# Final stage: where the last batch's first two tiles are transposed

### What does this kernel compute?

```python
theta = x @ w_theta
cos_t, sin_t = (np.cos(theta), np.sin(theta))
zr = x * cos_t
zi = x * sin_t
yr = np.einsum('ts,bsd->btd', w_tok_r, zr)
yi = np.einsum('ts,bsd->btd', w_tok_i, zi)
u = x + yr + yi
return u + np.maximum(u @ w_ch, 0.0)
```

### What does the change do?

The transposes of tiles 6 and 7 leave the closing loop. That of tile 6 now stands behind the fourth of the last six mix steps, that of tile 7 behind the sixth. All engines follow. The order of everything else stays.

```diff
+            if m == NT - 1:
+                beside[3] += [("again", QT, 0)]
+                beside[5] += [("again", QT + 1, 0)]
             for i, t in enumerate((4, 5, 0, 1, 2, 3) if m == 0 else range(QT)):
                 steps.append(("mix", m, t))
                 if m % QT == QT - 1:
                     steps.append(("add", m - QT + 1 + t, t))
                 steps += beside[i]
-        for t in range(QT + 1):
-            if t < QT:
-                steps.append(("again", QT + t, 0))
-            if t:
-                steps.append(("channel", QT + t - 1, 0))
+        for t in range(QT):
+            steps.append(("channel", QT + t, 0))
+            if t + 2 < QT:
+                steps.append(("again", QT + t + 2, 0))
```

### What does the profiler show before the change?

How to read it: one execution, slowest core, us unless ns; L and a number is a source line. 1 busy time by engine, 2 the same in 40 slices (tenths; PEclk the granted TensorE clock), 3 DMA queues, 4 the chain that set the end, 5 groups by cost and what they waited for, 6 DMA issues and landing times.

```text
span 717.2 us, 10761 instructions
## 1 busy us (share of the span) xinstructions
PE 707.4 (99%) x3746; PEld 606.0 (84%) x3746; DVE 405.7 (57%) x828; ACT 342.7 (48%) x694; POOL 329.2 (46%) x295
## 2 busy tenths in 40 slices
PE   7999999999999999999999999999999999999998
PEld 5899999999999897888888888888888888888876
DVE  5998998999999568432221121212424467744443
ACT  4999999999999665233111111111232433222111
POOL 5688888889979779553000000110053655211100
PEclk8999999999999999999999999999999999999999
DMA  6354555445432123220000001010012110000002
GB/s 183 95 137 109 138 135 144 107 122 142 115 90 79 31 59 117 73 90 30 0 1 1 0 1 45 31 50 0 1 46 87 45 67 15 4 27 16 16 30 88
DMA packets 39508, 45.97 MB, mean 64 GB/s; under 512 B 15546, under 2 KB 26936, under 8 KB 39456
## 3 DMA queue, kind: packets, MB, share of 16 engines
q1 hardware_dynamic: 36016, 41.16, 20.3%
q0 software_dynamic: 3296, 4.09, 2.4%
q10 hardware_dynamic: 144, 0.05, 0.0%
HBM read 29.23 MB, written 3.15 MB: 45 GB/s over the span
## 4 chain that ended last, share of the span: by engine, by line
PE 90%; DVE 6%; issue 1%; POOL 1%; ACT 1%; DMA 0%; DVEq 0%; POOLq 0%; ACTq 0%
PE PS L1035 21%; PE PS L1037 21%; PE PS L1036 21%; PE PS L1128 7%; PE PS L1173 4%; PE PS L1172 4%; PE PS L1191 4%; PE PS L1192 4%; DVE negmax L1422 1%; DVE ETL L1431 1%; PE PS L1283 1%; PE PS L1139 1%; PE PS L1208 1%; DMA const<-in_projb_dram 0%; DVE X L1399 0%
## 5 line engine op out<-in xcount | busy, mean ns | idle before, releaser
L1580 DVE SCALAR_TENSOR_TENSOR HL<-PS,HH 128x512 fp32r<-128x512 f32 x48 | 33.2, 691 | 154.3 <-ACT HH L1021 154.3
L1021 ACT ACTIVATE HH<-PS 128x512 fp32r<-128x512 f32 x48 | 28.7, 598 | 183.4 <-PE PS L1037 183.4
L903 ACT ACTIVATE E<-PS,bias,factor 128x768 f32<-128x768 f32 x96 | 95.5, 994 | 13.9 <-DVE factor L1425 7.7
L1422 DVE TENSOR_REDUCE negmax<-PS 128x1 f32<-128x768 f32 x96 | 91.0, 948 | 13.1 <-PE PS L1173 13.0
L1431 DVE TENSOR_TENSOR ETL<-PS,ETH 128x384 fp32r<-128x384 f32 x192 | 97.2, 547 | 1.3 <-ACT ETH L896 1.2
L896 ACT ACTIVATE ETH<-PS 128x384 fp32r<-128x384 f32 x192 | 83.4, 488 | 2.1 <-PE PS L1128 0.5
L1128 PE MATMUL PS<-ident,E 128*128 128x128 f32 x576 | 79.8, 274 | 0.1
L1035 PE MATMUL PS<-UTH,W 128*128 128x512 f32 x192 | 75.7, 394 | 0.0
L1035 PE MATMUL PS<-W2H,HH 128*128 128x512 f32 x192 | 74.8, 390 | 0.2 <-DVE HL L1580 0.2
L1037 PE MATMUL PS<-UTH,W 128*128 128x512 f32 x192 | 74.8, 390 | 0.0
L1037 PE MATMUL PS<-W2H,HL 128*128 128x512 f32 x192 | 74.7, 389 | 0.0
(11 more groups left out here) (205 smaller groups left out, 1553.8 us busy)
## 6 DMA issues: line engine op xcount, KB each, us to landing
RAW<-in_moe_w_ch_dram SPq DMA_DIRECT2D x32, 256.0 KB, 2.7
QK<-in_qk_dram SPq DMA_DIRECT2D x16, 384.0 KB, 4.3
VR<-in_v_dram SPq DMA_DIRECT2D x16, 192.0 KB, 2.7
out_dram<-fin SPq DMA_DIRECT2D x12, 256.0 KB, 2.0
QM<-TOPH SPq DMA_DIRECT2D x15, 192.0 KB, 2.8
KM<-TOPL SPq DMA_DIRECT2D x15, 192.0 KB, 3.1
TOPL<-QM SPq DMA_DIRECT2D x15, 192.0 KB, 2.7
TOPH<-TOPH SPq DMA_DIRECT2D x15, 192.0 KB, 3.0
```

The costliest lines, as they stand in the source:

```text
L903: nc.scalar.activation(E[:, tile % NE, :], s_bank(tile)[:, 0:S], ACT.Exp, bias=bias[:, t:t + 1], scale=factor[:, t:t + 1], accum_out=esum[ ...
L1422: nc.vector.tensor_reduce(negmax[:, t:t + 1], s_bank(tile)[:, 0:S], AX_X, ALU.max, negate=True).then_inc(s_max, 1)
```

### What were the times without the change?

| | |
|---|---|
| measured time, median of 3 | 718.14 us (718.07 to 718.44) |
| the profiled execution's own time | 718.99 us |
| its span in the trace | 717.2 us |
| TensorE matmul busy | 707.4 us, 99% |
| VectorE, ScalarE, GpSimd busy | 57%, 48%, 46% |
| mean granted clock | 0.995 |
| chain that ended last, by engine | PE 90%, DVE 6% |

### Did it help?

The edit hardly moved the run time (-0.36%).

The changed kernel took 715.31 us (median of 6, 714.86 to 717.42) beside 718.13 us (median of 6, 718.02 to 718.44) for the kernel before, ratio 0.9964 with the 95% interval [0.9951, 0.9976]. That is 2.8 us, where 1.27 us were forecast. The same two kernels, timed once more in a later session, took 716.54 us (12 executions) and 716.78 us (17), ratio 0.9988 [0.9977, 0.9999].

The account below looks back on a forecast made before the run. TensorE was taken to set the time in the closing stretch: 2.06 us gone, less 0.35 and 0.44 us coming back, saves 1.27 us of 718.14, giving 716.9 us, range 716.5 to 717.4 us.

Parts of the forecast that it names:

- What bounds the kernel there: Closing stretch: TensorE sets the time, its matmuls starting one behind the other, with one wait, 1.02 us idle.
- The sum: Closing stretch: 2.06 us go, 0.35 us return for tile 7's transposes and 0.44 us for tile 6's, 1.27 us saved.
- No new wait: Channel step of tile 6: tile 5's output frees its bank at 693.3, the step starts at 694.12, 0.8 us left.
- The feared way to 719.9 us: VectorE's order with tile 6's XTL inserted makes TensorE wait at channels 6 and 7, some 1.5 us each; slower: chance 0.03.
- the starting point: Whole kernel: the time before the change, 718.14 us, of which the 1.27 us saved were 0.18%.

### Why was the prediction wrong?

The forecast was 716.9 us (716.5 to 717.4) and most likely no change beyond 0.2%; measured were 715.31 us beside 718.13 us.

**The main cause of the 2.8 us.** Two things of about equal size. First, the wait for XTH and XTL (the high and low part of a transposed tile, made by ScalarE and VectorE) behind the last mix step is gone. By the traces that is worth 1.24 us, by medians of like executions 1.2 to 1.6 us. Second, about 1.5 us of the difference do not belong to the change but to the start of the program, which differs from execution to execution of either kernel. In some TensorE's granted clock falls to 1.2 of 2.4 GHz some 10 us after the start, for 3.4 us or 6.8 us in the traces, and the first six timings of the two kernels held, by their times, unlike shares of such executions.

Below, "clock held" are executions with a mean granted clock of 0.999 or 1.0, "clock fell" those with 0.998 or less. Over all 52 timings of the kernel before whose clock is on record, from two sessions, the median is 716.75 us where it held (30) and 718.41 us where it fell (22). For the changed kernel, 18 executions, these are 715.31 us (11) and 717.22 us (7). Like against like the change is worth 1.44 us and 1.19 us. In the one session that timed both kernels with every clock on record it was 1.22 us and 1.58 us, and with one narrow warm-up matmul added to both kernels 1.28 us and 1.35 us.

| | clock held | clock fell |
|---|---|---|
| kernel before | 716.75 us (30) | 718.41 us (22) |
| changed kernel | 715.31 us (11) | 717.22 us (7) |
| before, with a warm-up matmul more | 716.68 us (7) | 718.66 us (4) |
| changed, with a warm-up matmul more | 715.40 us (8) | 717.31 us (4) |

The two profiled executions, 4.3 us apart, split as follows: 1.21 us before 10.8 us, where the first projection ran at half the speed in the kernel before; 1.56 us up to 24 us, over the stretch at half clock; 0.25 us from there to the closing stage; 1.24 us in the closing stage. A third trace, of the changed kernel with the slow first projection and without the stretch at half clock, took 716.10 us and gives each part by itself: 1.07 us for the slow projection, 1.55 us for the stretch. The slow projection hardly moves the mean granted clock, so the groups of the table are mixed in that respect.

**What bounds the kernel there: right.** TensorE sets the end of the closing stage. In the kernel before it waited once, 1.02 us, and in the changed kernel's trace no wait of TensorE is left behind 272 us.

**The sum: right.** Forecast were 2.06 us gone (from the first of the eight transposes of tiles 6 and 7 to tile 6's channel step, its product with w_ch), 0.35 us back for tile 7's transposes and 0.44 us for tile 6's among the mix steps, together 1.27 us saved. In the trace of the changed kernel the place behind the last mix step takes 0.35 us, tile 6's transposes delay the next matmul by 0.35 us and the second one by 0.09 us, and the lead over the kernel before grows from 3.02 us ahead of the stage to 4.26 us at tile 6's channel step, by 1.24 us. With every tile's transposes placed directly ahead of its own channel step the kernel took 726.10 us (716.78 us for the kernel before beside it), with six waits of 1.46 us each: the handover through ScalarE and VectorE is what TensorE waits for when nothing stands between.

**No new wait: right.** The bank for tile 6's channel step had to be free of tile 5's output, forecast for 0.8 us ahead of need; in the trace that output ends at 689.61 + 0.69 = 690.30 and the step starts at 691.13, 0.83 us later. The feared way to 719.9 us, in which TensorE waits for the copies of ScalarE and VectorE at two channel steps, did not occur.

**The step that failed: the starting point.** The forecast took the 1.27 us off 718.14 us, the median of three timings that lay within 0.4 us, and gave the result a range of -0.4 and +0.5 us. So it put the variation of the start at nothing, without a reason; it doesn't speak of the clock. Those three and three more, 718.02 to 718.44 us, lie where the kernel lies when its clock falls (the clock of those timings is not on record, that of its profiled execution was 0.995). The kernel had a second place, 1.7 us lower, which none of them showed. Taken off 716.75 us, the place with the clock held, the same 1.27 us give 715.48 us; five of the changed kernel's first six executions had the clock held, 714.86 to 715.44 us. The other one, 717.42 us, was 0.7 us under the median of the kernel before. The page before did hold a sign, the mean of 0.995 and the first slice of the granted clock, which reads 8 where all others read 9:
```profile
PEclk8999999999999999999999999999999999999999
```

**Not the change's doing.** That the change might keep the clock up, by some effect of the new program on the start, was a fair rival with five of six against a kernel that always read 718. Timed again, on 12 and 17 executions, the changed kernel's clock fell in 6 and the old one's in 4, and the ratio shrank to 0.9988. An edit in the same stage that keeps the wait, tile 5's transposes one mix step later, gave 1.0002 [0.9988, 1.0015] and both groups again, 716.88 and 718.16 us.

The Trainium skill, "TensorE: Matmul & The Clock Gate", Part 1 (The HAM clock gate), says that the array's clock has a level of 1.2 and one of 2.4 GHz, and that how many of a kernel's first matmuls run at the lower one differs from run to run of the same kernel. The runs here agree: in one execution of the changed kernel its first two projection matmuls took 1.73 us to the next matmul's start, in another 0.91 us. The later stretch at half clock came in some executions of a kernel and not in others too; two neighbouring matmuls started 0.43 us apart in it and 0.23 us outside.

**What stays open.** Why all six first timings of the kernel before lay in the slower place. In one later session its clock fell in 18 of 35 executions, in another in 4 of 17, and even at the first rate six of six come up about twice in a hundred, so something that lasted through the first session may have favoured that place; nothing shows what. Open is also what decides whether the clock falls. In the kernel before TensorE did some 0.9 us of matmuls from 8.99 us on and then waited 0.88 us, and the clock fell in that wait. In an execution of the changed kernel of the same pattern, matmuls from 8.84 us and then a wait of 0.86 us, it stayed up. The 0.25 us of the two profiled executions' distance between 24 and 681 us were not followed; the kernel before has one wait of TensorE there, 0.2 us, that the changed one lacks.

### What carries over to other kernels?

When one engine sets the end and the work for it passes through two others first, put an independent piece of its own work between the transposes and their use: here 2.06 us at a handover became 0.35 us, at the price of 0.44 us where the transposes went. Sum such a change by start-to-start distances, not by idle time, which showed 1.46 us per place where 2.06 - 0.35 = 1.71 us were lost. Before a change of 0.2% is read from medians, list the granted clock of every execution and compare like with like, and read the first matmuls' distances in the trace as well, since the mean clock does not show their speed; a few timings that agree to 0.05% may all sit in the same one of two places.

### What was not expected of the hardware?

- On one core, with nothing changed, the executions of one kernel form two groups 1.7 us apart (716.75 and 718.41 us), told apart by the mean granted clock, 0.999 or more against 0.998 or less. A few executions stand outside, unexplained: of the kernel before 720.5 us at 0.998 and 718.54 us at 1.0, with a warm-up matmul more 718.83 us at 1.0 and 719.93 us at 0.997, and three with tile 5's transposes one mix step later near 719.1 us at 0.999.
- The warm-up matmuls matter by more than their length: with one of the two wide ones left out, whose matmuls took 1.3 us, the changed kernel took 717.27 us even where the clock held, 2.0 us more than with both.
- The first projection's two matmuls ran at different speeds in executions with the same work ahead of them: until the next matmul's start they took 1.73 us in the kernel before and 0.91 us in the changed one, though the granted clock reads 1.00 in both, so a full reading there does not vouch for the speed. It is not the change: another execution of the changed kernel took 1.73 us too. First the kernel before, then the changed one, then that other execution:

```profile
4.62 1.93 PE L1148 MATMUL PS<-QK,proj 128*44 128x512 f32 x2 [0.39 <-POOL proj L720]
6.35 0.87 PE L1149 MATMUL PS<-QK,proj 128*44 128x256 f32 x2
7.15 0.71 PE L1151 MATMUL PS<-E 128*128 128x128 f32 x4
```
```profile
4.50 1.07 PE L1150 MATMUL PS<-QK,proj 128*44 128x512 f32 x2 [0.27 <-POOL proj L722]
5.41 0.59 PE L1151 MATMUL PS<-QK,proj 128*44 128x256 f32 x2
5.93 0.71 PE L1153 MATMUL PS<-E 128*128 128x128 f32 x4
```
```profile
4.64 1.94 PE L1150 MATMUL PS<-QK,proj 128*44 128x512 f32 x2 [0.41 <-POOL proj L722]
6.37 0.69 PE L1151 MATMUL PS<-QK,proj 128*44 128x256 f32 x2
```
